# Block transposes on VectorE for five units of q and k, and the first combinations of x on GpSimd

### What does this kernel compute?

```python
# q, k, v: (4, 8, 576, 64) fp32, attention in chunks of 64 tokens
scores = (q_c @ k_c.T) / sqrt(64)                 # per batch, head, chunk
attn = exp(scores - max(scores)); attn = attn / (sum(attn) + 1e-9)
x = (attn @ v_c) as (2304, 512)                   # tokens x (heads * dims)
x = ((x @ w_a) * (x @ w_b)) @ w_out               # d_ff 1536
h = x @ w_in                                      # d_ff 2048
P = a[0] + a[1] * h + a[2] * h**2 + a[3] * h**3
Q = 1 + abs(b[0]) * abs(h) + abs(b[1]) * h**2
out = (P / (Q + 1e-6)) @ w_out2                   # (2304, 512) fp32
```

### What does the change do?

For the units 10, 12, 14, 16 and 17 q and k are loaded by eight transfers each, which put every block of 32 tokens by 32 dims where its transposed place is; VectorE's 32x32 transpose then writes `qT` and `kT` straight from the ring, in period p for unit p + 5. In this layout chunk and head have changed places in `qT` and `kT`, which `scores` allows for. TensorE's transposes and ScalarE's copies of these units are left out, and the waits that counted them follow. The loads of the first and second block of `w_a` and `w_b` go behind units 12 and 13 instead of 10 and 12. GpSimd makes all eight combinations of the first pair in one go, each in two halves, before its `sums(0)`; VectorE's `make_first_t` is gone. The diff is whole.

```diff
--- before.py
+++ after.py
@@ -66,6 +66,8 @@
     SCALE = 1.0 / math.sqrt(HD)
     QC = 1.0 + 1e-6
     SHIFT = 60
+    Q32 = 32
+    BLOCKED = (10, 12, 14, 16, 17)
 
 
     def by_token(x, chunk, n):
@@ -80,6 +82,18 @@
 
     def landed(slot, unit):
         return 16 * sum(loads(n) for n in range(slot, unit + 1, RING))
+
+    def qk_loads(unit):
+        return 8 if unit in BLOCKED else loads(unit)
+
+    def qk_landed(unit):
+        return 16 * sum(qk_loads(n) for n in range(unit % RING, unit + 1, RING))
+
+    def whole(unit):
+        return sum(n not in BLOCKED for n in range(unit + 1))
+
+    def whole_before(unit):
+        return max(n for n in range(unit) if n not in BLOCKED)
 
     with ExitStack() as ctx:
         def sb(name, shape, dt=F32):
@@ -323,14 +337,28 @@
                     sp.dma_start(dst[i * rows:(i + 1) * rows, :].rearrange("p (h d) -> p h d", h=H),
                                  by_token(x, 2 * unit + i, 2 // n)).then_inc(loaded, 16)
 
+            def load_blocked(x, dst, unit, loaded):
+                for tb in range(2):
+                    for c, dh in ((0, 0), (1, 0), (0, 1), (1, 1)):
+                        batch, chunk = divmod(2 * unit + c, NCH)
+                        at, tok = (2 * c + dh) * Q32, chunk * CH + tb * Q32
+                        to = dst[at:at + Q32, :].rearrange("p (h b d) -> p h b d", h=H, b=2)[:, :, tb, :]
+                        sp.dma_start(to, x[batch, :, tok:tok + Q32, dh * Q32:(dh + 1) * Q32].rearrange("h t d -> t h d")
+                                     ).then_inc(loaded, 16)
+
             def load_qk(unit):
                 slot = unit % RING
-                if unit >= RING:
-                    sp.wait_ge(qT_done, unit - RING + 1)
-                load(q, qk_raw(slot)[0], unit, q_loaded[slot])
-                if unit >= RING:
-                    sp.wait_ge(kT_done, unit - RING + 1)
-                load(k, qk_raw(slot)[1], unit, k_loaded[slot])
+                ld = load_blocked if unit in BLOCKED else load
+                if unit - RING in BLOCKED:
+                    sp.wait_ge(qT_copied, unit - RING + 1)
+                elif unit >= RING:
+                    sp.wait_ge(qT_done, whole(unit - RING))
+                ld(q, qk_raw(slot)[0], unit, q_loaded[slot])
+                if unit - RING in BLOCKED:
+                    sp.wait_ge(kT_copied, unit - RING + 1)
+                elif unit >= RING:
+                    sp.wait_ge(kT_done, whole(unit - RING))
+                ld(k, qk_raw(slot)[1], unit, k_loaded[slot])
 
             def load_v(unit):
                 if unit >= RING:
@@ -381,9 +409,9 @@
             for unit in range(2 * RING + 1, UNITS):
                 load_v(unit - RING)
                 load_qk(unit)
-                if unit == 10:
+                if unit == 12:
                     load_ab(0)
-                if unit == 12:
+                if unit == 13:
                     load_ab(1)
             sp.dma_start(coef[:, 0:4], a.partition_broadcast(P)).then_inc(coef_loaded, 16)
             sp.dma_start(coef[:, 4:6], b.partition_broadcast(P)).then_inc(coef_loaded, 16)
@@ -488,8 +516,33 @@
                                                    ALU.subtract)
                 last.then_inc(w2_ready, 1)
 
+            def combine(out, in0, in1, op):
+                for k in range(2):
+                    last = nc.gpsimd.tensor_tensor(out[:, k, :], in0[:, k, :], in1[:, k, :], op)
+                last.then_inc(t_made, 1)
+
+            def make_first_t():
+                raw, (t1, t2, t4) = x_raw(0), t_raw(0)
+                pool.wait_ge(ab_done, 2 * G1)
+                pool.wait_ge(x_hi_done, 2 * UPT)
+                pool.wait_ge(x_ready, 2 * UPT)
+                combine(raw, x_block(x_hi, 0, 0, 1), x_block(x_lo, 0, 0, 1), ALU.add)
+                pool.wait_ge(t_made, 1)
+                combine(t1, raw, x_block(x_hi, 0, 0, 0), ALU.subtract)
+                pool.wait_ge(t_made, 2)
+                combine(t1, t1, x_block(x_lo, 0, 0, 0), ALU.subtract)
+                combine(t4, x_block(x_hi, 0, 1, 1), x_block(x_lo, 0, 1, 1), ALU.add)
+                pool.wait_ge(t_made, 4)
+                combine(t2, t4, t1, ALU.subtract)
+                combine(raw, t4, raw, ALU.subtract)
+                pool.wait_ge(t_made, 6)
+                combine(t4, x_block(x_hi, 0, 1, 0), t2, ALU.subtract)
+                pool.wait_ge(t_made, 7)
+                combine(t4, t4, x_block(x_lo, 0, 1, 0), ALU.add)
+
             for i in range(FIRSTS):
                 rest_first(i)
+            make_first_t()
             sums(0)
             sums(1)
             rest_ws(0)
@@ -544,17 +597,17 @@
                 return last
 
             def transpose_q(u):
-                pe.wait_ge(q_loaded[u % RING], landed(u % RING, u))
+                pe.wait_ge(q_loaded[u % RING], qk_landed(u))
                 if u > 0:
-                    pe.wait_ge(qT_copied, u)
+                    pe.wait_ge(qT_copied, whole_before(u) + 1)
                 if u > 2 * RING:
                     pe.wait_ge(x_ready, u - RING + 1)
                 transposes(QT, qk_raw(u % RING)[0]).then_inc(qT_done, 1)
 
             def transpose_k(u):
-                pe.wait_ge(k_loaded[u % RING], landed(u % RING, u))
+                pe.wait_ge(k_loaded[u % RING], qk_landed(u))
                 if u > 0:
-                    pe.wait_ge(kT_copied, u)
+                    pe.wait_ge(kT_copied, whole_before(u) + 1)
                 if u > 2 * RING:
                     pe.wait_ge(x_ready, u - RING + 1)
                 transposes(KT, qk_raw(u % RING)[1]).then_inc(kT_done, 1)
@@ -573,9 +626,10 @@
                     pe.wait_ge(x_ready, RING + 1)
                 for r in range(HP):
                     for cc in range(2):
-                        at = slice((2 * r + cc) * CH, (2 * r + cc + 1) * CH)
                         for h in range(2):
-                            rows, half = slice(h * HD, (h + 1) * HD), h ^ cc
+                            row, col = (cc, h) if u in BLOCKED else (h, cc)
+                            rows, half = slice(row * HD, (row + 1) * HD), h ^ cc
+                            at = slice((2 * r + col) * CH, (2 * r + col + 1) * CH)
                             to = slice(D // 2 + r * CH, D // 2 + (r + 1) * CH)
                             last = nc.tensor.matmul(ps[half * CH:(half + 1) * CH, SC + cc, to],
                                                     qT[rows, at], kT[rows, at], start=True, stop=True)
@@ -596,8 +650,8 @@
                 if u == RING:
                     pe.wait_ge(sub_done, RING + 2)
                 elif u > RING:
-                    pe.wait_ge(qT_copied, min(u + RING, UNITS))
-                    pe.wait_ge(kT_copied, min(u + RING, UNITS))
+                    pe.wait_ge(qT_copied, whole_before(min(u + RING, UNITS)) + 1)
+                    pe.wait_ge(kT_copied, whole_before(min(u + RING, UNITS)) + 1)
                 vs = v_raw(u % RING)
                 for r in range(HP):
                     for cc in range(2):
@@ -904,7 +958,8 @@
                 scores(p + 4)
                 transpose_attn(p + 3)
                 merged_half(t, r, 0)
-                transpose_qk(p + 5)
+                if p + 5 not in BLOCKED:
+                    transpose_qk(p + 5)
                 merged_half(t, r, 1)
             times_v(UNITS - 3)
             scores(UNITS - 1)
@@ -951,13 +1006,13 @@
                 nc.scalar.copy(first_w(HI, at, to - at), y_flat[:, at:to]).then_inc(w_hi_done, 1)
 
             def copy_q(u):
-                act.wait_ge(qT_done, u + 1)
+                act.wait_ge(qT_done, whole(u))
                 if u > 0:
                     act.wait_ge(scores_done, u)
                 nc.scalar.copy(qT, ps[:, QT, :]).then_inc(qT_copied, 1)
 
             def copy_k(u):
-                act.wait_ge(kT_done, u + 1)
+                act.wait_ge(kT_done, whole(u))
                 if u > 0:
                     act.wait_ge(scores_done, u)
                 nc.scalar.copy(kT, ps[:, KT, :]).then_inc(kT_copied, 1)
@@ -1021,6 +1076,11 @@
 
             def copy_part(t, c):
                 act.wait_ge(part_done, DC * t + c + 1)
+                if t == TILES // 2:
+                    act.wait_ge(qT_copied, UNITS - RING + c // 2 + 1)
+                elif t > TILES // 2:
+                    act.wait_ge(qT_copied, UNITS)
+                    act.wait_ge(kT_copied, UNITS)
                 nc.scalar.copy(y_flat[:, t * 4 * TILE + c * TILE:t * 4 * TILE + (c + 1) * TILE],
                                ps[:, PART_BANKS[c], 0:TILE]).then_inc(part_copied, 1)
 
@@ -1080,7 +1140,7 @@
                     copy_part(t, 0)
                     copy_part(t, 1)
                 exp(p + 4)
-                if p + 5 < UNITS:
+                if p + 5 < UNITS and p + 5 not in BLOCKED:
                     copy_qk(p + 5)
                 if r < G1:
                     copy_b(G1 * t + r)
@@ -1332,30 +1392,12 @@
             shift(4)
```

(34 more changed lines are left out.)

### Where does the old version spend its time?

The page is one execution under the profiler, slowest core; times in us unless marked ns, Lnnn a source line. Parts: engine busy times, 40 slices in busy tenths (PEclk is TensorE's granted clock), DMA queues, the critical chain, the costliest instruction groups (busy, mean ns, idle before and its releaser), DMA issues.

```text
span 879.6 us, 14893 instructions
## 1 busy us (share of the span) xinstructions
PE 873.0 (99%) x5848; PEld 828.6 (94%) x5848; DVE 670.3 (76%) x887; ACT 504.5 (57%) x769; POOL 403.4 (46%) x482
## 2 busy tenths in 40 slices
PE   8999999999999999999999999999999999999998
PEld 7999999999999999999999999999998998998996
DVE  5777765667766677666565989988899899898887
ACT  5656654444444454444435787866666666665662
POOL 0330245999998899889974155300321022300000
PEclk9999999999999999999999999999999999999999
DMA  9985212222222222231211300011000200000002
GB/s 201 208 193 111 60 50 61 72 72 66 59 69 71 63 71 72 70 109 58 65 49 49 108 1 1 1 41 56 1 1 1 96 1 1 1 0 37 37 37 108
DMA packets 104261, 53.39 MB, mean 61 GB/s; under 512 B 58880, under 2 KB 95744, under 8 KB 104192
## 3 DMA queue, kind: packets, MB, share of 16 engines
q1 hardware_dynamic: 104192, 52.45, 22.4%
HBM read 47.71 MB, written 4.72 MB: 60 GB/s over the span
## 4 chain that ended last, share of the span: by engine, by line
PE 97%; SPq 1%; DMA 1%; DVE 0%; issue 0%; ACT 0%; DVEq 0%
PE ps L625 40%; PE ps L676 25%; PE ps L852 22%; PE ps L543 2%; PE ps L606 1%; PE ps L613 1%; PE ps L618 1%; PE ps L614 1%; PE ps L772 1%; PE ps L776 1%; PE ps L773 1%; SPq L323 1%; PE ps L580 1%; DMA y<-in_k 1%; PE ps L665 0%; DVE y L1510 0%
## 5 line engine op out<-in xcount | busy, mean ns | idle before, releaser
L625 PE MATMUL ps<-x_hi,w 128*128 128x384 f32 x864 | 230.4, 336 | 0.0
L852 PE MATMUL ps<-w,g_hi 128*128 128x512 f32 x576 | 177.5, 391 | 0.0
L487 POOL TENSOR_TENSOR w<-w 128x256 fp32r<-128x256 f32 x64 | 69.2, 1105 | 209.3 <-ACT w L1005 209.3
L625 PEld LDWEIGHTS ps<-x_hi,w 128*128 128x128 f32 x864 | 157.0, 188 | 1.8
L625 PE MATMUL ps<-x_lo,w 128*128 128x384 f32 x432 | 144.7, 335 | 0.0
L676 PE MATMUL ps<-x_hi,w 128*128 128x384 f32 x480 | 133.8, 334 | 0.0
L852 PEld LDWEIGHTS ps<-w,g_hi 128*128 128x128 f32 x576 | 107.4, 188 | 21.0 <-ACT g_hi L1244 0.4
L625 PE MATMUL ps<-g_hi,w 128*128 128x384 f32 x480 | 126.5, 334 | 0.0
L852 PE MATMUL ps<-w,g_lo 128*128 128x512 f32 x288 | 112.1, 392 | 0.0
L472 POOL TENSOR_TENSOR w<-w 128x256 fp32r<-128x256 f32 x112 | 86.0, 807 | 50.9 <-ACT w L992 49.8
L1397 DVE TENSOR_TENSOR y<-y,ps 128x384 f32<-128x384 f32 x120 | 65.2, 552 | 52.8 <-PE ps L625 52.5
(11 more groups left out here) (125 smaller groups left out, 1633.8 us busy)
## 6 DMA issues: line engine op xcount, KB each, us to landing
w<-in_moe_w_out SPq DMA_DIRECT2D x31, 256.0 KB, 3.1
out<-y SPq DMA_DIRECT2D x18, 256.0 KB, 2.0
y<-in_q SPq DMA_DIRECT2D x16, 256.0 KB, 4.6
y<-in_k SPq DMA_DIRECT2D x16, 256.0 KB, 4.6
y<-in_v SPq DMA_DIRECT2D x16, 256.0 KB, 4.8
w<-in_moe_w_a SPq DMA_DIRECT2D x16, 256.0 KB, 3.1
w<-in_moe_w_b SPq DMA_DIRECT2D x16, 256.0 KB, 3.5
w<-in_moe_w_in SPq DMA_DIRECT2D x16, 256.0 KB, 3.9
```

What stands on the lines that cost most here:

```text
L487: last = nc.gpsimd.tensor_tensor(lo[:, at:at + HALF], raw[:, at:at + HALF], hi[:, at:at + HALF], ALU.subtract)
L625: last = nc.tensor.matmul(dst, left, right, start=n == 0, stop=n == 3 * len(pairs) - 1)
L852: last = nc.tensor.matmul(out_bank(n), left[:, 2 * (m % 2) + e, u * P:(u + 1) * P], w[:, slot2(fp), right, DC * HALF + e * D:DC * HALF + ( ...
```

### How long did it take before?

| | before |
|---|---|
| median of 3 runs | 882.12 us (881.91 to 882.38) |
| profiled execution | 881.54 us, span 879.6 us |
| TensorE busy | 873.0 us, 99% |
| VectorE busy | 670.3 us, 76% |
| ScalarE busy | 504.5 us, 57% |
| GpSimd busy | 403.4 us, 46% |
| chain that ended last | TensorE 97% |
| DMA share, 30 to 60 us | 0.96 |
| DMA share, 60 to 90 us | 0.61, 0.48, 0.62 per 10 us |

### Did it help?

About level: a run takes 0.19% more time than it did.

| | before | changed |
|---|---|---|
| median (lowest to highest), 20 runs each | 881.97 us (881.72 to 884.39) | 884.8 us (881.4 to 887.99) |
| ratio to before | | 1.0019 (95% interval 1.0011 to 1.0028) |
| profiled execution | 881.54 us, span 879.6 us | 883.62 us, span 881.8 us |
| TensorE busy | 873.0 us | 870.9 us |
| GpSimd busy | 403.4 us | 418.0 us |

The changed kernel is slower, and its runs lie 6.6 us apart where those of the kernel before lie within 2.7 us. The ratio is estimated from the single runs and is not the quotient of the two medians, which is 1.0032; both say slower. 15 of the 20 runs have a mean granted clock of 0.998 or less and took 883.24 us or more; the other five have 0.999 or 1.0 and took 881.4 to 882.11 us.

What follows compares the result with a forecast made beforehand. The prediction took TensorE, busy for 99% of the span, to set the time. From 882.12 us it took 3.95 us for removed transposes and added 1 us for stalls, giving 879.2 us, range 877.4 to 882.6.

Steps and rivals of the forecast that it cites:

- The step that 5 x 0.79 = 3.95 us come off TensorE: Up to about 115 us, eight q and k transposes hold TensorE 0.79 us in each of five periods; removing them saves 3.95 us.
- The step that a block transpose takes 0.6 to 0.7 us: VectorE gains two 32x32 transposes per affected period, 0.6 to 0.7 us each, and loses eight combinations: 0.95 us becomes about 1.3.
- The step that allows 1 us for stalls by VectorE: Slack before attn shrinks from 1.3 to 0.2 us and GpSimd slows VectorE's division to 0.95 us; stalls add 1 us.
- The step that sets 6 to 10 us of issues a unit against 13 us between most blocked units: Load queue: 16 issues instead of 2 take 6 to 10 us per blocked unit; units 16 and 17 have least room.
- The prediction's case for slower: Block transposes of about 1.1 us and last two units' loads 2 to 3 us late: about 883.5 us; chance of slower 0.12.

### Why the prediction of a gain was wrong

**The outcome and its cause.** The kernel went from 881.97 to 884.8 us (ratio 1.0019) and did not gain, because the 16 small transfers of the last blocked unit, unit 17, hold the one in-order queue of loads for 9 us, right behind another 9 us for unit 16. v of unit 15, which stands behind them, was issued at 105.51 us instead of 89.66, landed at about 109.7, and TensorE, ready at 106.93, stood idle for 2.84 us; its granted clock then fell to 0.50, that is 1.2 GHz. A lower mean clock, 0.998 or less, is in 15 of the 20 runs. With unit 17 alone loaded by its two ordinary transfers, the other four still in blocks, the kernel took 879.8 us, ratio 0.9973 (0.9962 to 0.9983). With all five units loaded so it took 879.57 us. So the whole loss hangs on the block load of that last unit, given the others ahead of it.

**The sum, from the traces.** Starts of TensorE's periods in the two profiled executions give:

| term | us |
|---|---|
| transposes off TensorE, 5 x (6.73 - 5.85) | -4.4 |
| waits for a PSUM bank being copied to y, periods 5 and 11, 2 x 0.56 | +1.1 |
| waits for attn, periods 6 and 8, 0.54 + 0.47 | +1.0 |
| wait for v of unit 15, period 12, 8.77 - 5.85 | +2.9 |
| half clock in period 13, 7.40 - 5.85 | +1.55 |
| sum | +2.15 |

The spans differ by 881.8 - 879.6 = 2.2 us. Without the last two terms the sum is -2.3 us, and the two kernels without the last unit's block load measured -2.2 and -2.4 us. The forecast of 879.2 us was a sum of -3.95 and +1 us, that is -2.95: apart from the queue and the clock it was about 0.65 us too low, and that it came so near is in part luck, since the transposes were worth 0.45 us more than it said and a wait of 1.1 us was missing.

**The step that 5 x 0.79 = 3.95 us come off TensorE: right, a little small.** A period without transposes is 0.88 us shorter.

**The step that a block transpose takes 0.6 to 0.7 us, taken from other passes of VectorE over 128x512: right.** They took 0.70 and 0.67 us.

**The step that allows 1 us for stalls by VectorE: right in kind and size, but incomplete.** The size was an allowance and not worked out, so that it was met is in part luck. The waits for `attn` came to 1.0 us, both where GpSimd was at its combinations or sums and the division took 1.22 or 0.94 us in place of 0.69. The Trainium skill (SBUF — State Buffer, "SBUF: two separate sides") says that a VectorE instruction with two SBUF inputs and a GpSimd instruction that reads SBUF lock each other out of a shared port pair; the trace agrees as far as it goes, since the subtraction that reads PSUM (L1329 of the changed kernel, 128x512) stayed at 0.69 us beside GpSimd. But a small operation with one such input (L1341, 128x8) went from 0.17 to 0.62 us beside it, so the trace does not show two inputs to be the condition. GpSimd's part by itself, with all units transposed by TensorE, took 882.18 us beside 881.94, no measurable difference. The 1.1 us of waits for the copies to y was not foreseen: the transposes had covered ScalarE's copy of a PSUM bank that TensorE reuses, so two of the five units were worth 0.32 us and not 0.88.

**The step that sets 6 to 10 us of issues a unit against 13 us between most blocked units, and puts the cost of the queue at nothing: here the prediction failed.** The size of the issues was right: 8.8 to 9.9 us for each of the five units, 9.0 for unit 17. It said that units 16 and 17 have the least room, but the sum has no term for them, and it did not follow the queue to the loads of v behind them. Units 16 and 17 follow each other, so the queue was taken from 86.15 to 104.50 us but for one load of v, and what stands behind in the same queue came late: the loads of v for units 15 to 17. That is a wait of 2.9 us, and 1.55 us of half clock behind it, where the sum had nothing. The prediction's case for slower spoke of loads of the last two units landing 2 to 3 us late, but named no load of v, and tied them to block transposes of 1.1 us each that stall TensorE in all five periods, which did not occur. Issuing v of unit 15 ahead of unit 17's blocks gave 881.61 us, ratio 0.9994 (0.9986 to 1.0003): the wait for v goes, and period 13 becomes 1.7 us longer, 1.00 us of it waiting for `attn`, because VectorE stood 2.13 us at k of unit 17 with the softmax of unit 16 behind it. So the order of the queue alone brings the kernel back to the time before, and fewer issues for unit 17 bring the gain.

**Clock: not in the sum at all.** In the profiled execution the granted clock was 1.00 up to 110 us, while TensorE idled, 0.50 from 111 to 114 us, and 1.00 again from 115; the matmuls went from 0.33 to 0.52 us. With 24 unused transposes put into the wait, the period after it lasted 5.85 us at clock 1.00 although the wait had grown to 3.7 us, ten of 11 runs kept a mean clock of 0.999 or more, and the median was 882.95 us, against 884.8 for the changed kernel in 20 runs and 882.88 in 12 more of the same code. So the fall goes with the idle time: with the same work behind a filled wait the clock stays up. How much it adds to the median is not settled by these runs, since the two sets of the changed kernel differ by as much. Within these 32 runs, those with a mean clock of 0.999 or more have a median of 881.8 us and the others of 885.1 us, but a longer wait may be what both the time and the clock follow. The Trainium skill (TensorE: Matmul & The Clock Gate, "What's actually happening") says that the chip's look at TensorE's activity does not start with the kernel, so that the same kernel meets it differently from run to run; the runs fit that, with 20 of 32 at a lower mean clock and 12 not, but do not show it, since the length of the wait differs between executions too (2.84 and 2.13 us in the two traces).

### What carries over to other kernels?

Splitting one load into many small ones costs first the queue that issues them, here 9 us a unit, while the time of all packets on the DMA engines went only from 22.4% to 22.8% of the span. Count issues times the time of one, and then follow the queue to every load behind them, whichever tensor they are for. An instruction taken off the limiting engine is worth its time only where nothing else was being waited out under it; look at what the engine does next and when that became ready. And where a stream is otherwise gapless, a gap of a few us can cost more than itself, through the clock.

### What did the runs show of the hardware?

- One issue of a 32 KB block transfer takes as long as one of 256 KB: 3.91 us for eight, 0.49 us each, back to back with the DMA engines 38% busy (100 to 105 us), beside 0.45 to 0.58 us for an ordinary load of q or v. The Trainium skill (DMA: Bandwidth & Descriptors, "Anatomy of one DMA — SWDGE (gpsimd) path") gives about 50 ns for the sequencer's dispatch on GpSimd's path. No run here issues on that path; for SyncE's queue the 0.49 us measured are the number to reckon with.
- A 32x32 block transpose by VectorE of 128x512 fp32 takes 0.67 to 0.70 us, the time of a plain pass.
- The granted clock fell to 0.50 about 1 us after TensorE resumed from a gap of 2.84 us, and in another trace of the same kernel just as it resumed from a gap of 2.13 us. It was back at 1.00 by 115 and 114 us, with TensorE busy all the time since the gap.
